# Attention and two mixtures on one core: the row maxima of two score steps taken off together, on four groups of 32 rows

## The chip, the cores and the metric

The kernel runs on one core of one Trainium2 chip. The metric is the device time of a run in microseconds (us), the median of several runs.

## The reference, cut to what matters

Three parts follow each other. Only the first, an attention over 32 heads (576 pooled queries, 1152 keys, head dimension 64), is touched:

```python
q_pool = q.reshape(B, H, S // 2, 2, D).mean(axis=3)
scores = scale * np.matmul(q_pool, k.transpose(0, 1, 3, 2))
scores = scores - np.max(scores, axis=-1, keepdims=True)
attn = np.exp(scores)
attn = attn / (np.sum(attn, axis=-1, keepdims=True) + 1e-09)
out = np.matmul(attn, v)
```

Its output, as 2304 tokens of 512 numbers, goes through a mixture of 8 experts (`_moe_ref`, with a balanced gate) and a second mixture over 32 slots (`_moe2_ref`). Inputs and outputs are float32.

## The kernel before, in words

The attention takes the heads in 16 pairs, one head in partitions 0 to 63 and the other in 64 to 127 (`side` 0 and 1), and each pair in two halves of 288 queries, so there are 32 halves, numbered n. It needs the scores twice.

- A natural piece (`natural`, L289 to L303, "N" below) has queries in partitions and 384 keys in the free dimension. It has three products (high and low parts of q and k), each for two sides: 6 matmuls at L301 of 64 rows by 116 columns, moving 384. VectorE takes the maximum over each piece (`maxima`, L496). There are 15 pieces to a pair, and they are made one pair ahead: 9 during a pair's even half and 6 during its odd half.
- A score step (`scores`, L305 to L319, "S" below) has 128 keys in partitions and the 288 queries of the half in the free dimension. It has the same three products for two sides (6 matmuls at L315, 64 rows by 128 columns, moving 288), and then the maxima taken off, with two more matmuls at L318: their weights `max_rows_of` are one in rows 0 and 1 of each side's 64 rows and zero elsewhere, and what they stream, `max_row`, holds the negated maximum there as a high and a low part. ScalarE takes the exponential of each step (L424). There are 9 steps to a half.

The two sides' matmuls lie on different rows of the array. In the trace they are a couple that starts at nearly the same time (x2 in the rows).

`row_phase` (L97 to L105) writes the order of a half: N S N S ..., and what is left over at its end (no N for the last pair, and S S S at the end of an odd half). After a half's row phase TensorE turns the next maxima (`turn_max`, L272), turns pieces of k or q of a later pair (`turn`, L254 to L260), and multiplies the exponentials with v (`times_v`, L327, 128 rows by 64 columns) while it also adds up the keys (`add_keys`, L286). Then comes the next half.

The products of N, S and `turn` go to four PSUM places of two banks, `ring[0]` to `ring[3]`. `FOURTH` gives place 3 to every fourth item of a row phase (index 2, 6, ...) but for its last three, and the others go round the first three places. Before TensorE writes into a place, `place` waits (L231 to L236) until its last content is read: by VectorE's maximum for N, by ScalarE's exponential for S, by VectorE's low part for `turn`. With the order N S N S the pieces N of a row phase use two places and the steps S the other two. Outside the row phases `ring[3]` is the accumulator of `times_v` and of L286; so the item of index 2 waits for ScalarE's copy of it (L430) and for VectorE's L477.

`columns` (L498 to L509) makes the negated maxima ready for turning once three (or two) tiles of queries are through: VectorE takes the minimum over the parts (L503), and writes the high part (L507) and the low part (L509) into columns 0 and 1 of each side's 64 in `neg_col`. Then VectorE adds the guard and inverts the sums (L477, L479), and splits what was turned (L466, or L469 and L471). GpSimd adds up the exponentials (L560, L563), pools q (L551), and multiplies with the inverse (L569). ScalarE also copies what was turned (L403 to L414) and the outputs.

Of the kernel before, what the change touches and what calls it, by code (L numbers as in the profile page):

```python
# [4 lines left out]
F32 = mybir.dt.float32  # L5
F32R = mybir.dt.float32r
ALU = mybir.AluOpType
# [3 lines left out]
P = 128  # L11
B, H, S, D = 4, 8, 1152, 64
# [4 lines left out]
KT = S // P  # L17
# [28 lines left out]
def attention(nc, q, k, v, ident, ident_zero, ident_ready, xraw, gate, gate_in, gate_made, ring, wring, w2_in, w2_turned, w2_kept, early_w2, prefetch):  # L46
# [10 lines left out]
    SH = SQ // 2  # L57
# [9 lines left out]
    KQ = 3  # L67
# [30 lines left out]
    def row_phase(n):  # L98

        made = [("nat", p, i) for p, i in nats_at(n)]  # L100
        steps = [("s", n // 2, KT * (n % 2) + j) for j in range(KT)]
        first = [steps.pop(0), ("turn", 1, 1)] if n == 0 else []
        mixed = [x for pair in zip(made, steps) for x in pair]
        both = min(len(made), len(steps))
        return first + mixed + made[both:] + steps[both:]  # L105

    EARLY_ORDER = [CHUNKS * t + c for c in range(CHUNKS) for t in range(FIRST_TILES)]
    W2_BEHIND = {2: [0], 4: [1], 6: [2], 8: [3, 4, 5]}
# [17 lines left out]
    with ctx:  # L126
# [10 lines left out]
        k_hi = [sb(f"k_hi{i}", [P, S], F32R) for i in range(KQ)]  # L137
        k_lo = [sb(f"k_lo{i}", [P, S], F32R) for i in range(KQ)]
        q_hi = [sb(f"q_hi{i}", [P, SQ], F32R) for i in range(KQ)]
        q_lo = [sb(f"q_lo{i}", [P, SQ], F32R) for i in range(KQ)]  # L140
        max_row = [sb(f"max_row{i}", [P, SQ], F32R) for i in range(2)]
        max_rows_of = sb("max_rows_of", [P, P], F32R)
        neg_part = [sb(f"neg_part{i}", [P, TILES, 2, CHUNKS]) for i in range(2)]
        neg_max = sb("neg_max", [P, TILES, 2])
        neg_col = sb("neg_col", [P, TILES, 2, D], F32R)
# [10 lines left out]
        consts = sem("consts")  # L156
# [3 lines left out]
        high = sem("high")  # L160
        low = sem("low")
        nat_made = sem("nat_made")
        max_done = sem("max_done")
        neg_step = sem("neg_step")
        col_made = sem("col_made")
        max_turned = sem("max_turned")
        row_kept = sem("row_kept")
        st_made = sem("st_made")
# [59 lines left out]
        def _(pe):  # L228
# [9 lines left out]
            def place(kind, p, n):  # L238

                for last in WAS[kind, p, n]:  # L240
                    read(*last)
                return buffer(kind, p, n)
# [59 lines left out]
                                         start=(m == 0), stop=(m == 2))  # L302
                last.then_inc(nat_made, 1)  # L303

            def scores(p, s):  # L305

                half, j = s // KT, s % KT
                if j == 0:
                    pe.wait_ge(row_kept, 2 * p + half + 1)
                to = place("s", p, s)  # L310
                keys, qs = slice(j * P, (j + 1) * P), slice(half * SH, (half + 1) * SH)
                for m, (a, b) in enumerate(((k_hi, q_hi), (k_hi, q_lo), (k_lo, q_hi))):
                    for side in range(2):
                        rows = slice(D * side, D * (side + 1))
                        pe.matmul(to[:, side, 0:SH], a[p % KQ][rows, keys], b[p % KQ][rows, qs], start=(m == 0), stop=False)  # L315
                for side in range(2):
                    rows = slice(D * side, D * (side + 1))
                    last = pe.matmul(to[:, side, 0:SH], max_rows_of[rows, :], max_row[p % 2][rows, qs], start=False, stop=True)  # L318
                last.then_inc(st_made, 1)  # L319

            def times_v(p, s):
                j, g = s % KT, STEPS * p + s
# [17 lines left out]
            def put(kind, p, n):  # L340
                if kind == "w2":
                    turn_w2(n)
                elif kind == "s":
                    scores(p, n)
                elif kind == "nat":
                    natural(p, n)
                else:
                    turn(p, n)
# [3 lines left out]
                put(kind, p, n)  # L352
            pe.wait_ge(w2_kept, EARLY_QUADS)
            turn_max(0, 0)
            pe.wait_ge(consts, 4)
            for n in range(LAST_HALF + 1):
                for at, (kind, a, i) in enumerate(row_phase(n)):
                    if at == 2 and n >= 1:
# [96 lines left out]
        def _(dve):  # L455
# [42 lines left out]
            def columns(p, i):  # L498

                t0, t1 = TURN_TILES[i]  # L500
                n = 2 * p + i
                dve.wait_ge(max_done, NAT_NUMBER[p, CHUNKS * t1 - 1] + 1)
                dve.tensor_reduce(neg_max[:, t0:t1, :], neg_part[p % 2][:, t0:t1, :, :], AX.X, ALU.min).then_inc(neg_step, 1)  # L503
                dve.wait_ge(neg_step, 2 * n + 1)
                if p >= 1:
                    dve.wait_ge(max_turned, n - 1)
                dve.tensor_copy(neg_col[:, t0:t1, :, 0], neg_max[:, t0:t1, :]).then_inc(neg_step, 1)  # L507
                dve.wait_ge(neg_step, 2 * n + 2)
                dve.tensor_tensor(neg_col[:, t0:t1, :, 1], neg_max[:, t0:t1, :], neg_col[:, t0:t1, :, 0].bitcast(F32), ALU.subtract).then_inc(col_made, 1)  # L509

            for i in range(2):
                dve.memset(neg_part[i][:, :, :, :], 0.0).then_inc(cleared, 1)
# [31 lines left out]
        @block.gpsimd  # L544
        def _(pool):
            def pool_q(p):
                if p >= 2:
                    pool.wait_ge(turned, turns(p - 2))
                pool.wait_ge(q_in[p % 2], 32 * (p // 2 + 1))
                pool.wait_ge(pooled, p)  # L550
                pool.tensor_tensor(q_sum[p % 2][:, :, :, :].rearrange("p j a d -> p a j d"), q_raw[p % 2][:, :, :, 0:D], q_raw[p % 2][:, :, :, D:2 * D], ALU.add).then_inc(pooled, 1)  # L551

            def add(p, s):

                g, n, j = STEPS * p + s, 2 * p + s // KT, s % KT
                pool.wait_ge(exp_done, g + 1)
                if j == 1:
                    if n >= 2:
                        pool.wait_ge(sum_made, n - 1)
                    pool.tensor_tensor(acc[n % 2][:, :, :], pt[(g - 1) % PTS][:, :, :], pt[g % PTS][:, :, :], ALU.add).then_inc(added, 1)  # L560
                else:
                    pool.wait_ge(added, (KT - 1) * n + j - 1)
                    pool.tensor_tensor(acc[n % 2][:, :, :], acc[n % 2][:, :, :], pt[g % PTS][:, :, :], ALU.add).then_inc(added, 1)  # L563

            def finish(n):
                p, half = n // 2, n % 2
                pool.wait_ge(inverted, n + 1)
                pool.wait_ge(o_kept, n + 1)
                pool.tensor_tensor(xraw[:, p, half * SH:(half + 1) * SH], o_sb[n % 2][:, :], inv[n % 2][:, :], ALU.mult).then_inc(x_done, 1)  # L569

            make_identity(nc, ident, ident_zero, ident_ready)
            pool.memset(ones_d[:, :], 1.0).then_inc(consts, 1)
            pool.memset(max_rows_of[:, :].bitcast(F32), 0.0).then_inc(consts, 1)
            pool.wait_ge(consts, 2)
            for side in range(2):
                pool.memset(max_rows_of[D * side:D * side + 2, :].bitcast(F32), 1.0).then_inc(consts, 1)
            pool.wait_ge(consts, 4)
            pool_q(1)
            for n in range(LAST_HALF + 1):
                p, half = n // 2, n % 2  # L580
                for j in range(1, KT):
                    if n < LAST_HALF:
                        add(p, KT * half + j)
                    if half == 0 and j == 4 and p + 2 < PAIRS:
                        pool_q(p + 2)
                if n >= 1:
                    finish(n - 1)
# [981 lines left out]
```

## Time and profile before

| what | value |
|---|---|
| median of 3 runs | 1760.02 us (1759.65 to 1761.26) |
| profiled execution, its time | 1759.83 us |
| its span | 1758.0 us |
| TensorE busy | 1701.5 us, 97% of the span |
| VectorE, ScalarE, GpSimd busy | 58%, 44%, 25% |
| attention, some 9 to 504 us | TensorE, with VectorE and GpSimd at 75 to 85% |
| mixtures, from some 510 us | TensorE, and GpSimd nearly idle |

The page gives the busy time of each engine and, in 40 slices of 44 us, its busy share in tenths. The attention ends in the twelfth slice. TensorE matmuls overlap: a matmul's duration runs until its last result, and the next one starts earlier. So in the rows the distance of two starts tells what a matmul costs, and not its duration.

### The profile page before, as it was taken

To read this page: it belongs to the slowest core of one execution; us is meant where nothing else is said; L and a number is where in the kernel's file an instruction comes from. 1 tells how busy PE (TensorE), PEld (TensorE's weight loads), DVE (VectorE), ACT (ScalarE), POOL (GpSimd) and SP (SyncE) were. 2 spreads that over 40 slices of the span, in tenths; PEclk is the share of its full clock that TensorE was granted. 3 is DMA by queue.
4 is the path that set the end of the run, shared out by engine and by line. 5 is a ranking of instruction groups with operands and counts; after the bars stand their busy time and mean duration, and the time that the engine had idled before them with its cause. 6 is when DMAs were issued, how large, how long until landed. Compare 5 with 4: busy or idle time off the path is not lost.

```text
span 1758.0 us, 31758 instructions
## 1 busy us (share of the span) xinstructions
PE 1701.5 (97%) x13225; PEld 1305.3 (74%) x13225; DVE 1022.1 (58%) x1299; ACT 775.0 (44%) x1156; POOL 430.7 (25%) x327
## 2 busy tenths in 40 slices
PE   7999999999999999999999999999999999999875
PEld 6888888888866877777777777777777777777433
DVE  6878787878744555555555555555555555555201
ACT  3444444444456444444444444454444444544101
POOL 3788888888840000000000000000000000000000
PEclk9999999999999999999999999999999999999997
DMA  9531222322035444444444444443434434454998
GB/s 277 166 81 43 71 53 56 68 42 55 15 120 195 161 148 144 136 151 132 144 145 132 148 140 139 138 142 134 146 133 152 146 132 144 162 189 154 384 421 343
DMA packets 158815, 258.57 MB, mean 147 GB/s; under 512 B 46721, under 2 KB 65153, under 8 KB 152577
## 3 DMA queue, kind: packets, MB, share of 16 engines
q1 hardware_dynamic: 158672, 256.54, 44.4%
q8 instruction: 106, 1.74, 0.4%
q14 instruction: 37, 0.29, 0.1%
HBM read 251.79 MB, written 9.96 MB: 149 GB/s over the span
## 4 chain that ended last, share of the span: by engine, by line
PE 61%; DMA 5%; ACT 2%; DVE 2%; issue 1%; SPq 0%; DVEq 0%
PE ring L1017 44%; PE ring L1027 7%; PE ring L1039 4%; PE ring L1074 4%; DMA wring<-in_moe_w_dram 2%; DMA xraw<-in_moe_w_dram 1%; DVE w_lo L1306 1%; DMA h_t<-in_moe_w_dram 1%; ACT w_hi L1202 1%; PE ring L929 1%; PE ring L940 1%; PE ring L1125 1%; DMA out_dram<-wring 0%; ACT hring L1209 0%; ACT x_split L1194 0%
## 5 line engine op out<-in xcount | busy, mean ns | idle before, releaser
L1017 PE MATMUL ring<-w_hi,x_split 128*128 128x512 f32 x2304 | 790.8, 404 | 3.3 <-DVE w_lo L1306 2.5
L1017 PEld LDWEIGHTS ring<-w_hi,x_split 128*128 128x128 f32 x2304 | 432.8, 188 | 116.7 <-issue 24.6
L1017 PE MATMUL ring<-w_lo,x_split 128*128 128x512 f32 x1152 | 449.9, 391 | 0.0
L1306 DVE TENSOR_TENSOR w_lo<-w_raw,w_hi 128x1024 fp32r<-128x1024 f32 x288 | 356.6, 1239 | 155.5 <-ACT w_hi L1202 155.5
L1247 ACT ACTIVATE wring<-ring,pw 128x512 f32<-128x512 f32 x218 | 150.1, 689 | 435.5 <-PE ring L1017 435.5
L1348 DVE COPY h_t<-ring 128x512 f32<-128x512 f32 x288 | 199.1, 691 | 236.6 <-PE ring L1027 236.5
L563 POOL TENSOR_TENSOR acc<-acc,pt 128x576 f32<-128x576 f32 x217 | 307.7, 1418 | 30.3 <-POOL acc L563 0.9
L1202 ACT ACTIVATE w_hi<-w_raw 128x1024 fp32r<-128x1024 f32 x288 | 302.6, 1051 | 0.0
L1486 POOL TENSOR_TENSOR x_split<-xraw,x_split 128x512 fp32r<-128x512 f32 (+1 forms) x20 | 23.6, 1186 | 980.5 <-ACT x_split L1194 980.5
L496 DVE TENSOR_REDUCE neg_part<-ring 116x2 f32<-116x768 f32 (+1 forms) x240 | 229.2, 958 | 44.5 <-PE ring L301 25.3
L1017 PEld LDWEIGHTS ring<-w_lo,x_split 128*128 128x128 f32 x1152 | 217.5, 189 | 37.9
L424 ACT ACTIVATE pt<-ring 128x576 f32<-128x576 f32 x288 | 181.7, 655 | 108.3 <-PE ring L318 105.0
L327 PE MATMUL ring<-pt,v_raw 128*64 128x288 f32 x1152 | 152.3, 409 | 0.0
L1027 PE MATMUL ring<-ident,wring 128*128 128x128 f32 x872 | 130.3, 271 | 0.4 <-ACT wring L1247 0.4
L1027 PEld LDWEIGHTS ring<-ident,wring 128*128 128x128 f32 x872 | 108.0, 139 | 28.6 <-issue 0.6
L327 PEld LDWEIGHTS ring<-pt,v_raw 128*64 128x64 f32 x1152 | 79.8, 137 | 56.1 <-issue 2.9
L1247 ACT ACTIVATE hring<-ring,pw 128x512 f32<-128x512 f32 x70 | 48.2, 689 | 135.5 <-PE ring L1017 135.5
L301 PE MATMUL ring<-k_hi,q_hi 64*116 64x384 f32 (+1 forms) x480 | 85.5, 352 | 3.0 <-DVE neg_part L496 3.0
L315 PE MATMUL ring<-q_hi,k_hi 64*128 64x288 f32 x576 | 85.7, 294 | 1.3 <-issue 1.2
L315 PE MATMUL ring<-q_lo,k_hi 64*128 64x288 f32 x576 | 85.0, 291 | 0.0
L315 PE MATMUL ring<-q_hi,k_lo 64*128 64x288 f32 x576 | 84.9, 291 | 0.0
L318 PE MATMUL ring<-max_row,max_rows_of 64*128 64x288 f32 x576 | 84.8, 291 | 0.0
(201 smaller groups left out, 1683.8 us busy)
## 6 DMA issues: line engine op xcount, KB each, us to landing
w_raw<-in_moe_w_dram SPq DMA_DIRECT2D x288, 512.0 KB, 3.5
wring<-in_moe_w_dram SPq DMA_DIRECT2D x37, 1024.0 KB, 11.7
q_raw<-in_q_dram SPq DMA_DIRECT2D x32, 288.0 KB, 5.9
v_raw<-in_v_dram SPq DMA_DIRECT2D x16, 576.0 KB, 4.7
xraw<-in_moe_w_dram SPq DMA_DIRECT2D x9, 1024.0 KB, 18.2
k_raw<-in_k_dram SPq DMA_DIRECT2D x30, 288.0 KB, 7.2
hring<-in_moe_w_dram SPq DMA_DIRECT2D x6, 1024.0 KB, 22.9
out_dram<-wring SPq DMA_DIRECT2D x9, 512.0 KB, 4.2
```

The lines of the kernel that those rows point to most:

```text
L301: last = pe.matmul(to[0:TQ[t], side, 0:SC], a[p % KQ][rows, Q0[t]:Q0[t] + TQ[t]], b[p % KQ][rows, c * SC:(c + 1) * SC], start=(m == 0), st ...
L315: pe.matmul(to[:, side, 0:SH], a[p % KQ][rows, keys], b[p % KQ][rows, qs], start=(m == 0), stop=False)
L327: last = pe.matmul(pv[D * side:D * (side + 1), 0:SH], v_raw[p % 2][:, side, j, :], pt[g % PTS][:, side, :], start=(j == 0), stop=(j == KT ...
L424: act.activation(pt[g % PTS][:, :, :], buffer("s", p, s)[:, :, 0:SH], ACT.Exp).then_inc(exp_done, 1)
L496: dve.tensor_reduce(neg_part[p % 2][0:TQ[t], t, :, c], buffer("nat", p, n)[0:TQ[t], :, 0:SC], AX.X, ALU.max, negate=True).then_inc(max_don ...
L563: pool.tensor_tensor(acc[n % 2][:, :, :], acc[n % 2][:, :, :], pt[g % PTS][:, :, :], ALU.add).then_inc(added, 1)
L1017: last = pe.matmul(h_ps[n % 3][:, :], a[:, k, toks], w[:, k, :], start=(k == 0 and m == 0), stop=(k == DK - 1 and m == 2))
L1027: last = pe.transpose(t_ps[n % 2][:, j * P:(j + 1) * P], h_slot(n)[:, j * P:(j + 1) * P], ident[:, :])
L1202: act.activation(w1_hi[v % 2][:, 2 * c:2 * c + 2, :], w1_raw[:, 2 * (p % RAWS):2 * (p % RAWS) + 2, :], ACT.Copy).then_inc(w_high, 1)
L1247: act.activation(h_slot(n), h_ps[n % 3][:, :], ACT.Relu, scale=pw[:, t, u // HALVES:u // HALVES + 1]).then_inc(h_kept, 1)
L1306: dve.tensor_tensor(w1_lo[v % 2][:, 2 * c:2 * c + 2, :], w1_raw[:, 2 * (p % RAWS):2 * (p % RAWS) + 2, :], w1_hi[v % 2][:, 2 * c:2 * c + 2, ...
L1348: dve.tensor_copy(h_t[:, v % TURNED, :, i * P:(i + 1) * P], t_ps[n % 2][:, :].rearrange("p (j n) -> p j n", j=FB)).then_inc(t_kept, 1)
```

## The change

- In `row_phase`, two pieces N and then two steps S follow each other: N N S S N N S S .... Of these four the first S has index 2, so place 3 now goes to steps and not to pieces. A row phase's pieces N still go to two places and its steps to two.
- `steps_of` joins the steps that stand next to each other by twos; 9 steps of a half give four pairs and one single step, in all halves 128 pairs and 32 singles.
- `scores` takes such a pair: three products of the first step, then four matmuls of 32 rows that take off the maxima of both steps, and then the three products of the second, which now add to the maxima. Before these four, it waits for the place of the second step. The maxima of the first step use rows 0 to 31 and 64 to 95, those of the second 32 to 63 and 96 to 127. A single step has two matmuls of 32 rows.
- `columns` writes the high and the low part twice, in columns 0, 1, 32 and 33 of each side, and `max_rows_of` is one in rows 0, 1, 32, 33, 64, 65, 96 and 97 (two more memsets at the start).

```diff
--- before.py
+++ after.py
@@ -100,9 +100,22 @@
         made = [("nat", p, i) for p, i in nats_at(n)]
         steps = [("s", n // 2, KT * (n % 2) + j) for j in range(KT)]
         first = [steps.pop(0), ("turn", 1, 1)] if n == 0 else []
-        mixed = [x for pair in zip(made, steps) for x in pair]
-        both = min(len(made), len(steps))
-        return first + mixed + made[both:] + steps[both:]
+        mixed = []
+        while made or steps:
+            mixed += made[:2] + steps[:2]
+            made, steps = made[2:], steps[2:]
+        return first + mixed
+
+    def steps_of(n):
+
+        row, out = row_phase(n), []
+        for i, x in enumerate(row):
+            if x[0] == "s":
+                if i > 0 and row[i - 1][0] == "s" and len(out[-1]) == 1:
+                    out[-1].append(x[2])
+                else:
+                    out.append([x[2]])
+        return out
 
     EARLY_ORDER = [CHUNKS * t + c for c in range(CHUNKS) for t in range(FIRST_TILES)]
     W2_BEHIND = {2: [0], 4: [1], 6: [2], 8: [3, 4, 5]}
@@ -302,21 +315,35 @@
                                          start=(m == 0), stop=(m == 2))
                 last.then_inc(nat_made, 1)
 
-            def scores(p, s):
-
-                half, j = s // KT, s % KT
-                if j == 0:
+            def scores(p, steps):
+
+
+                half = steps[0] // KT
+                qs = slice(half * SH, (half + 1) * SH)
+
+                def products(s, to, is_last):
+                    keys = slice(s % KT * P, (s % KT + 1) * P)
+                    for m, (a, b) in enumerate(((k_hi, q_hi), (k_hi, q_lo), (k_lo, q_hi))):
+                        for side in range(2):
+                            rows = slice(D * side, D * (side + 1))
+                            last = pe.matmul(to[:, side, 0:SH], a[p % KQ][rows, keys], b[p % KQ][rows, qs], start=(m == 0 and not is_last), stop=(m == 2 and is_last))
+                    return last
+
+                if steps[0] % KT == 0:
                     pe.wait_ge(row_kept, 2 * p + half + 1)
-                to = place("s", p, s)
-                keys, qs = slice(j * P, (j + 1) * P), slice(half * SH, (half + 1) * SH)
-                for m, (a, b) in enumerate(((k_hi, q_hi), (k_hi, q_lo), (k_lo, q_hi))):
+                to = [place("s", p, steps[0])]
+                products(steps[0], to[0], False)
+                if len(steps) == 2:
+                    to.append(place("s", p, steps[1]))
+                for i in range(len(steps)):
                     for side in range(2):
-                        rows = slice(D * side, D * (side + 1))
-                        pe.matmul(to[:, side, 0:SH], a[p % KQ][rows, keys], b[p % KQ][rows, qs], start=(m == 0), stop=False)
-                for side in range(2):
-                    rows = slice(D * side, D * (side + 1))
-                    last = pe.matmul(to[:, side, 0:SH], max_rows_of[rows, :], max_row[p % 2][rows, qs], start=False, stop=True)
-                last.then_inc(st_made, 1)
+                        at = D * side + D // 2 * i
+                        rows = slice(at, at + D // 2)
+                        last = pe.matmul(to[i][:, side, 0:SH], max_rows_of[rows, :], max_row[p % 2][rows, qs], start=(i == 1), stop=(i == 0))
+                    if i == 0:
+                        last.then_inc(st_made, 1)
+                if len(steps) == 2:
+                    products(steps[1], to[1], True).then_inc(st_made, 1)
 
             def times_v(p, s):
                 j, g = s % KT, STEPS * p + s
@@ -341,7 +368,9 @@
                 if kind == "w2":
                     turn_w2(n)
                 elif kind == "s":
-                    scores(p, n)
+                    for steps in steps_of(n // KT + 2 * p):
+                        if steps[0] == n:
+                            scores(p, steps)
                 elif kind == "nat":
                     natural(p, n)
                 else:
@@ -352,7 +381,7 @@
                 put(kind, p, n)
             pe.wait_ge(w2_kept, EARLY_QUADS)
             turn_max(0, 0)
-            pe.wait_ge(consts, 4)
+            pe.wait_ge(consts, 6)
             for n in range(LAST_HALF + 1):
                 for at, (kind, a, i) in enumerate(row_phase(n)):
                     if at == 2 and n >= 1:
@@ -504,9 +533,11 @@
                 dve.wait_ge(neg_step, 2 * n + 1)
                 if p >= 1:
                     dve.wait_ge(max_turned, n - 1)
-                dve.tensor_copy(neg_col[:, t0:t1, :, 0], neg_max[:, t0:t1, :]).then_inc(neg_step, 1)
+                twice = neg_max[:, t0:t1, :].unsqueeze(3).broadcast_to([P, t1 - t0, 2, 2])
+                high, low = (neg_col[:, t0:t1, :, :].rearrange("p t a (b d) -> p t a b d", b=2)[:, :, :, :, i] for i in range(2))
+                dve.tensor_copy(high, twice).then_inc(neg_step, 1)
                 dve.wait_ge(neg_step, 2 * n + 2)
-                dve.tensor_tensor(neg_col[:, t0:t1, :, 1], neg_max[:, t0:t1, :], neg_col[:, t0:t1, :, 0].bitcast(F32), ALU.subtract).then_inc(col_made, 1)
+                dve.tensor_tensor(low, twice, high.bitcast(F32), ALU.subtract).then_inc(col_made, 1)
 
             for i in range(2):
                 dve.memset(neg_part[i][:, :, :, :], 0.0).then_inc(cleared, 1)
@@ -572,9 +603,9 @@
             pool.memset(ones_d[:, :], 1.0).then_inc(consts, 1)
             pool.memset(max_rows_of[:, :].bitcast(F32), 0.0).then_inc(consts, 1)
             pool.wait_ge(consts, 2)
-            for side in range(2):
-                pool.memset(max_rows_of[D * side:D * side + 2, :].bitcast(F32), 1.0).then_inc(consts, 1)
-            pool.wait_ge(consts, 4)
+            for at in range(0, P, D // 2):
+                pool.memset(max_rows_of[at:at + 2, :].bitcast(F32), 1.0).then_inc(consts, 1)
+            pool.wait_ge(consts, 6)
             pool_q(1)
             for n in range(LAST_HALF + 1):
                 p, half = n // 2, n % 2
```

## Rows read from the trace of the kernel before

**Rows 1.** The page: busy time, and the clock line of its 40 slices.

```profile
PE 1701.5 (97%) x13225; PEld 1305.3 (74%) x13225; DVE 1022.1 (58%) x1299; ACT 775.0 (44%) x1156; POOL 430.7 (25%) x327
...
PEclk9999999999999999999999999999999999999997
```

**Rows 2.** Busy time in stretches (start:end us, engines, clock, DMA share, GB/s).

```profile
213.40:229.30 15.90, 15.90 (x178) 13.36 (x176) 13.92 (x16) 7.57 (x12) 13.90 (x11) 1.00 0.53 112
```

**Rows 3.** Timeline of TensorE, N S N in an even half, then S S (start, length).

```profile
213.46 0.43 PE L301 MATMUL ring<-k_hi,q_hi 64*116 64x384 f32 x2
213.73 0.34 PE L301 MATMUL ring<-k_hi,q_lo 64*116 64x384 f32 x2
...
214.62 0.34 PE L301 MATMUL ring<-k_hi,q_hi 64*116 64x384 f32 x2
...
215.15 0.29 PE L315 MATMUL ring<-q_hi,k_hi 64*128 64x288 f32 x2
...
215.67 0.34 PE L301 MATMUL ring<-k_hi,q_hi 64*116 64x384 f32 x2
...
205.56 0.30 PE L318 MATMUL ring<-max_row,max_rows_of 64*128 64x288 f32 x2
...
205.83 0.29 PE L315 MATMUL ring<-q_lo,k_hi 64*128 64x288 f32 x2
...
206.10 0.30 PE L318 MATMUL ring<-max_row,max_rows_of 64*128 64x288 f32 x2
```

**Rows 4.** The same, where TensorE goes over to 128 rows.

```profile
207.16 0.29 PE L318 MATMUL ring<-max_row,max_rows_of 64*128 64x288 f32 x2
207.38 0.52 PE L272 MATMUL ring<-ident,neg_col 116*128 116x116 f32 x3
```

**Rows 5.** The same, from 128 rows back to 64, in half 30.

```profile
209.94 0.66 PE L327 MATMUL ring<-pt,v_raw 128*64 128x288 f32 x4
...
482.97 0.41 PE L327 MATMUL ring<-pt,v_raw 128*64 128x288 f32 x2
483.32 0.40 PE L315 MATMUL ring<-q_hi,k_hi 64*128 64x288 f32 x2
483.56 0.30 PE L315 MATMUL ring<-q_lo,k_hi 64*128 64x288 f32 x2
```

**Rows 6.** The only matmuls of 32 rows that use four row groups (L1184).

```profile
1741.40 0.40 PE L1184 MATMUL ring<-hring,xraw 32*128 32x128 f32 x4 [0.40 <-ACT hring L1293]
...
1741.40 0.52 PE L1184 MATMUL ring<-hring,xraw 32*128 32x128 f32 x8 [0.40 <-ACT hring L1293]
...
1741.40 0.64 PE L1184 MATMUL ring<-hring,xraw 32*128 32x128 f32 x12 [0.40 <-ACT hring L1293]
```

**Rows 7.** Timeline of VectorE in an even half, and at 34.5 us.

```profile
214.29 9.41 DVE L496 TENSOR_REDUCE neg_part<-ring 116x2 f32<-116x768 f32 x9 [0.88 <-PE ring L301]
...
223.94 0.62 DVE L507 CAST neg_col<-neg_max 128x6 fp32r<-128x6 f32 x1
224.60 1.32 DVE L509 TENSOR_TENSOR neg_col<-neg_max,neg_col 128x6 fp32r<-128x6 f32 x1
226.10 0.46 DVE L477 TENSOR_SCALAR inv<-ring 128x288 f32<-128x288 f32 x1 [0.18 <-PE ring L286]
...
230.21 0.96 DVE L496 TENSOR_REDUCE neg_part<-ring 116x2 f32<-116x768 f32 x1 [0.58 <-PE ring L301]
...
34.50 1.81 DVE L496 TENSOR_REDUCE neg_part<-ring 116x2 f32<-116x768 f32 x2
```

**Rows 8.** Timeline of GpSimd over the same even half.

```profile
222.71 1.83 POOL L551 TENSOR_TENSOR q_sum<-q_raw 96x768 f32<-96x768 f32 x1
224.49 6.10 POOL L563 TENSOR_TENSOR acc<-acc,pt 128x576 f32<-128x576 f32 x4
```

**Rows 9.** Waits of 40 to 460 us (engine, tile, line, releaser; total, times, longest).

```profile
PE ring L301 <- DVE neg_part L496: 1.1, 1, 1.1
```

**Rows 10.** TensorE after the wait in half 0.

```profile
36.37 0.43 PE L301 MATMUL ring<-k_hi,q_hi 64*116 64x384 f32 x2 [1.82 <-DVE neg_part L496]
```

## The prediction

> **What bounds the kernel now.** I read the page first. TensorE is busy 97% of the span, and its granted clock is in the top tenth in nearly every slice, the higher of its levels, 2.4 GHz [rows 1]. Then busy time in stretches: in one even half of the attention (213.4 to 229.3) TensorE is busy for all of 15.9 us, VectorE and GpSimd for 13.9 each, ScalarE for 7.6 [rows 2]. So TensorE sets the pace here, and VectorE and GpSimd have 2.0 us to spare in the worst halves. Then the timeline of TensorE. A piece N starts at 214.62, the S behind it at 215.15 and the next N at 215.67: 0.53 and 0.52 us [rows 3]. Where steps follow each other, the maxima of one start at 205.56 and those of the next at 206.10, 0.54 us for four couples of matmuls; a couple costs 0.13 [rows 3]. Last the waits: from 40 to 460 us TensorE's matmuls of a piece waited for a maximum of VectorE once, 1.1 us [rows 9]. Its time there is the sum of its own instructions, and what the change does to that sum arrives in full.
>
> **What is removed.** In a pair of steps two couples that take off the maxima become four matmuls side by side, if these cost what one couple costs. That four of 32 rows do run side by side is seen once: four last 0.40 us, eight 0.52 and twelve 0.64, so 0.12 for each further four [rows 6]; these stream 128 columns in plain float32. Taken for 288 columns at a couple's price, a pair saves 0.13 us: 128 x 0.13 = 16.8 us. A pair's eight couples become seven groups; nothing else leaves.
>
> **What is added on TensorE: two changes of shape in each pair.** Now all of N and S have 64 rows, and TensorE changes shape only at the end of a row phase and at the end of the products with v. After the change each pair goes from 64 rows to 32 and back. No row shows 64 beside 32, but every change of shape that the timeline has costs time:
> - From 64 rows to 128, the first start comes 0.22 us after the last couple, not 0.13: 0.09 more [rows 4].
> - From 128 x 64 back to 64 rows, the first start comes 0.35 us after the last couple (482.97 to 483.32), where two such couples lie 0.25 apart (0.66 for two, 0.41 for one): 0.10 more [rows 5]. And the second couple comes 0.24 after the first, not 0.13: another 0.11 [rows 5]. No wait is in it.
>
> I read it so: with a change of shape the next matmul waits until the last one has almost left the array, and the weights for the second can't be loaded behind the first. For 64 to 32 I take 0.09, since it too leaves the 64-row shape. For 32 to 64 I take 0.10 and 0.11, since it too enters it. That is 0.30 for a pair. Bounds: 0.18 if only the two waits are paid and no second couple is late, 0.41 if the group of 32 pays 0.11 of its own, as the second couple of [rows 5] does. Below nothing is excluded, as no row shows a shape changed for less than no change; that it costs nothing at all is a rival. Net for a pair: 0.30 - 0.13 = +0.17, with ends +0.05 and +0.28. For 128 pairs: +21.8 us, with ends +6 and +36.
>
> The single step, the ninth of each half, saves nothing. It goes to 32 rows (0.09), and behind it nearly always comes `turn_max` or the products with v, where the shape changes today too. 32 x 0.09 = 2.9 us; in half 1 one piece N follows, 0.2 more. Together +3.1.
>
> The Trainium skill has a rule for this: "TensorEngine Tiling (Array Packing)", Key Properties, says that changing the tiling mode, not just the tile, drains TensorE, and it counts 64 rows and 32 rows as two modes. By that rule the two changes are paid in each pair and the sum is the one below; the trace's rows for other shapes agree with it (0.09 and 0.10 on leaving). The page "TensorE: Matmul & The Clock Gate", Part 3, names only the row groups that an instruction uses and lets different groups overlap, with no word of a mode. By that the four would simply join in and the sum would be that of the first rival below; no row here tells between the two for 64 and 32.
>
> **What is moved: N N S S.** Pieces N still have two places, but now they come by twos, so the fourth N needs the maximum of the second sooner. Count from the first N's start. A first piece after the products with v starts at 213.46 and its maximum at 214.29, 0.83 later; its second couple comes after 0.27 and not the usual 0.17, so 0.73 for an undisturbed piece [rows 3, 7]. VectorE's next maximum starts 0.85 behind it when it is ready (two take 1.81, one 0.96), at 1.58, and it ends at 2.54 [rows 7]. The fourth N could start at 2 x 1.05 + 0.17 + 0.53 = 2.80. That is 0.26 later, so no wait. This cover is made of the very cost above: with changes of shape for free the fourth N would be ready at 2.50, and wait. The steps have ScalarE behind them, busy less than half of the time [rows 2]; the items of index 2 wait for L430 and L477, which are over when the first N of the half starts plus 1.05. I count nothing. Before the four maxima TensorE also waits for the second step's place, 0.4 us sooner than before; behind that wait stand the products of that step and the next N. The place's last exponential or maximum is two items and more away: nothing.
>
> **VectorE, GpSimd and ScalarE.** L507 and L509 write 12 numbers for 6, 8 for 4. Their time isn't the numbers: 0.62 and 1.32 us at 223.94 and 224.60, and both end within 0.03 us of the end of a GpSimd add or pooling (222.71 + 1.83, 224.49 to some 225.9) [rows 7, 8]. So it is a wait for GpSimd, and the numbers add under 0.02 us. Behind it L477 had 0.18 us idle and the next half's first maximum 0.58 [rows 7]: 0.76 us of cover. Were that gone by 0.5 us in each of 15 even halves, it would be 7 us at most, and less by what covers the fourth N. As halves get longer, GpSimd is further on at that moment, and I put it at nothing. Memsets at the start: TensorE's first step waits for the maxima anyway; nothing. No DMA is moved.
>
> **Where waits give something back.** In half 0 TensorE waits 1.82 us for a maximum [rows 10], and in half 1 it has a wait too, 1.1 us [rows 9]. Up to 0.7 us of added work in each is hidden there: -1.5 at most, 0 at least; I take -1.0.
>
> **Sum.** +21.8 + 3.1 - 1.0 = +23.9 us. The profiled execution had 1759.83 us, 0.2 below the median of the runs shown. From the second decimals the term of a pair is a little high (0.13 stands for 0.133), 0.5 us for 128 of them. I forecast 1783.4 us.
>
> **Rivals.**
> - *Shapes of 64 and 32 rows change for free.* For it: no row shows that pair of shapes. Against it: every other change costs 0.09 or more. Then a pair saves 0.13, but the fourth N is ready at 2.50 and may start at 2.54 plus some 0.05, and it starts slowly (0.10), which with N's first pair early every other time takes about half of the gain back. 7 groups N N S S in each of 15 pairs of halves keep 0.06, the 23 other pairs all of 0.13: -6.3 - 3.0 = -9, so 1751 us; without any wait -17, so 1743. It is the side that is not slower; it decides where two changes together cost less than 0.13 us.
> - *Only the waits of the changes, no late second couple.* 128 x 0.05 + 3 = +9: 1769 us. For it: no row shows how soon weights can be loaded behind a group of 32 rows. Against it: the entry to 64 rows from another shape shows 0.11 [rows 5].
> - *The four don't run side by side* when they stream at the faster rate, or the first two hold up the last two. A pair then saves nothing: +17 on top, 1800 us. For it: the only row with four is another type and shorter. Against it: that row.
> - *VectorE comes late* by GpSimd's adds: up to +7, 1790.
>
> **Chances.** Forecast 0.74 (its own range 1773 to 1799, VectorE's rival in it), waits alone 0.07, free 0.10, not side by side 0.06, else 0.03. The range from 1768 to 1800 takes in the first, the second and half of the fourth. Faster by over 0.2% (3.5 us, about what a measurement of this kernel can tell from no change) 0.10; within 0.2% 0.03; slower 0.87.
>
> **What would show it.** In the changed kernel's timeline the four at L318's place start within 0.02 us of each other, some 0.22 after the products; the next products 0.23 after them; the second couple 0.24 after the first. A group N N S S lasts 2.27 us, against 2.11. An even and an odd half together grow by some 1.5 us (8 x 0.17 + 2 x 0.09), and the mixtures keep their time to 1 us. If the four start 0.13 after the products, and the products 0.13 after them, the first rival holds, and "PE ring L301 <- DVE neg_part" must have grown. If VectorE's lateness counts, those waits stand there although the changes are paid.

## The result and the profile after

| | before | after |
|---|---|---|
| median | 1760.06 us (1759.65 to 1761.26) | 1797.41 us (1795.48 to 1798.52) |
| profiled execution | 1759.83 us, span 1758.0 | 1796.52 us, span 1794.7 |

The ratio is 1.021 (95% interval 1.0197 to 1.0223): the change makes the kernel 37.3 us slower. I had forecast 1783.4 us, 23.4 more, with a range to 1800. The side, the cause and the range were right; the size that I forecast was 63% of what came.

The page after (lines that answer to [rows 1]), and the busy time of one even half (answering to [rows 2]; columns as there):

```profile
PE 1742.0 (97%) x13225; PEld 1303.5 (73%) x13225; DVE 1012.1 (56%) x1299; ACT 774.0 (43%) x1156; POOL 429.6 (24%) x329
...
PEclk9999999999999999999999999999999999999997
```

```profile
226.60:243.80 17.20, 17.20 (x180) 13.24 (x178) 13.19 (x17) 7.34 (x12) 13.96 (x11) 1.00 0.51 104
```

TensorE is still busy for all of the half, but the half is 17.2 us long. VectorE and GpSimd are busy for 13.2 and 14.0 us of it, so they now have over 3 us to spare.

Timeline of TensorE, one group N N S S in an even half (start, length):

```profile
229.23 0.30 PE L329 MATMUL ring<-q_hi,k_lo 64*128 64x288 f32 x2
229.46 0.40 PE L342 MATMUL ring<-max_row,max_rows_of 32*128 32x288 f32 x4
229.79 0.40 PE L329 MATMUL ring<-q_hi,k_hi 64*128 64x288 f32 x2
230.03 0.29 PE L329 MATMUL ring<-q_lo,k_hi 64*128 64x288 f32 x2
...
230.29 0.34 PE L314 MATMUL ring<-k_hi,q_hi 64*116 64x384 f32 x2
...
232.67 0.34 PE L314 MATMUL ring<-k_hi,q_hi 64*116 64x384 f32 x2
```

The group goes from the N at 230.29 to the N at 232.67, 2.38 us, where two N S took 2.11 [rows 3]. The four matmuls of 32 rows (229.46) start together, 0.23 after the products at 229.23, and the next products come 0.33 behind them, at 229.79; their second couple comes another 0.24 later. Without a change of shape each of these distances is 0.13.

The weight loads (PEld) of the same stretch show where a part of this goes:

```profile
229.10 0.20 PEld L329 LDWEIGHTS ring<-q_hi,k_lo 64*128 64x128 f32 x2
229.46 0.19 PEld L342 LDWEIGHTS ring<-max_row,max_rows_of 32*128 32x128 f32 x4 [0.16 <-issue]
229.79 0.19 PEld L329 LDWEIGHTS ring<-q_hi,k_hi 64*128 64x128 f32 x2
229.90 0.19 PEld L329 LDWEIGHTS ring<-q_lo,k_hi 64*128 64x128 f32 x2
```

The weights of the products at 229.23 began to load at 229.10, 0.13 ahead, while the couple before was running. Those of the group of 32 rows and of the first products behind it begin at 229.46 and 229.79, when their own matmuls start, so here nothing is loaded ahead across a change of shape. The next couple's load then begins 0.11 after that (229.90), and its matmuls 0.13 behind the load, which makes the 0.24.

Where no N lies between, in half 30: the group of four in four pairs that follow each other, and then the single step and what follows it:

```profile
520.46 0.40 PE L342 MATMUL ring<-max_row,max_rows_of 32*128 32x288 f32 x4
...
521.78 0.40 PE L342 MATMUL ring<-max_row,max_rows_of 32*128 32x288 f32 x4
...
523.11 0.40 PE L342 MATMUL ring<-max_row,max_rows_of 32*128 32x288 f32 x4
...
524.43 0.41 PE L342 MATMUL ring<-max_row,max_rows_of 32*128 32x288 f32 x4
...
525.53 0.29 PE L329 MATMUL ring<-q_hi,k_lo 64*128 64x288 f32 x2
525.75 0.40 PE L342 MATMUL ring<-max_row,max_rows_of 32*128 32x288 f32 x2
526.08 0.41 PE L285 MATMUL ring<-ident,neg_col 116*128 116x116 f32 x2
```

A pair lasts 1.32 us (524.43 - 520.46 is 3.97 for three), two steps before 1.07. The single step's maxima come 0.22 after its products, and `turn_max` (L285 here) comes 0.33 behind them.

Waits of 40 to 460 us (engine, tile, line, releaser; total, times, longest):

```profile
PEld ring L342 <- issue: 20.5, 126, 0.2
...
PE ring L314 <- DVE neg_part L525: 1.5, 1, 1.5
```

The second row answers to [rows 9]: TensorE's matmuls of pieces wait for a maximum once, as before. The first row is new. It is idle time of the weight loads alone, up to 0.2 us before a group of 32 rows, and the profile shows no other engine that they wait for.

The length of the halves, from one of ScalarE's copies of the accumulator (once in a half) to the next, for all kernels of this study. "First" is the start of the first copy.

| kernel | first | even | odd | half 30 | half 31 | median less before |
|---|---|---|---|---|---|---|
| before | 44.5 | 15.94 | 14.21 | 10.34 | 10.00 | |
| after | 44.9 | 17.20 | 15.42 | 11.55 | 11.24 | +37.3 |
| e1_order | 46.2 | 16.08 | 14.31 | 10.33 | 9.97 | +5.9 |
| e2_seven | 46.6 | 15.82 | 14.18 | 10.32 | 9.99 | +2.1 |
| e3_single64 | 47.5 | 16.99 | 15.23 | 11.35 | 11.03 | +32.9 |
| e4_twice32 | 44.9 | 17.70 | 16.01 | 12.10 | 11.77 | +53.9 |
| e5_each32 | 45.7 | 19.13 | 17.47 | 13.63 | 13.28 | +97.0 |
| e6_high_only | 41.8 | 15.94 | 14.21 | 10.34 | 10.00 | -4.6 |

Each of these halves, with pieces N or without, grew by 1.21 to 1.26 us; half 1 grew by 1.6. The mixtures kept their time: from their first transposes to the end it is 1246.7 us in both traces.

### The profile page after: what moved, and what is told of

Its sections match the earlier page's. It is cut to its first block, busy times and chain, and to the rows that moved or that the text cites. A ratio compares the mean times of both kernels' runs of the same rounds, so it can differ in the third digit from the quotient of the medians.

```text
span 1794.7 us, 31759 instructions
## 1 busy us (share of the span) xinstructions
PE 1742.0 (97%) x13225; PEld 1303.5 (73%) x13225; DVE 1012.1 (56%) x1299; ACT 774.0 (43%) x1156; POOL 429.6 (24%) x329
## 4 chain that ended last, share of the span: by engine, by line
PE 60%; DMA 5%; ACT 2%; DVE 2%; issue 1%; DVEq 0%; SPq 0%
PE ring L1048 43%; PE ring L1058 6%; PE ring L1070 4%; PE ring L1105 4%; DMA wring<-in_moe_w_dram 3%; PE ring L960 1%; DVE w_lo L1337 1%; DMA h_t<-in_moe_w_dram 1%; ACT w_hi L1233 1%; PE ring L971 1%; PE ring L1156 1%; DMA out_dram<-wring 0%; ACT x_split L1225 0%; PE ring L1081 0%; ACT hring L1240 0%
## 5 line engine op out<-in xcount | busy, mean ns | idle before, releaser
L525 DVE TENSOR_REDUCE neg_part<-ring 116x2 f32<-116x768 f32 (+1 forms) x240 | 219.6, 954 | 75.4 <-PE ring L314 75.1
L329 PE MATMUL ring<-q_hi,k_hi 64*128 64x288 f32 x576 | 99.2, 341 | 0.6 <-issue 0.6
L314 PE MATMUL ring<-k_hi,q_hi 64*116 64x384 f32 (+1 forms) x480 | 85.1, 351 | 3.8 <-DVE neg_part L525 3.7
L314 PE MATMUL ring<-k_hi,q_lo 64*116 64x384 f32 (+1 forms) x480 | 81.3, 335 | 0.0
```

The costliest lines, as they stand in the source:

```text
L314: last = pe.matmul(to[0:TQ[t], side, 0:SC], a[p % KQ][rows, Q0[t]:Q0[t] + TQ[t]], b[p % KQ][rows, c * SC:(c + 1) * SC], start=(m == 0), st ...
L329: last = pe.matmul(to[:, side, 0:SH], a[p % KQ][rows, keys], b[p % KQ][rows, qs], start=(m == 0 and not is_last), stop=(m == 2 and is_last))
L525: dve.tensor_reduce(neg_part[p % 2][0:TQ[t], t, :, c], buffer("nat", p, n)[0:TQ[t], :, 0:SC], AX.X, ALU.max, negate=True).then_inc(max_don ...
```

## Experiments

### e1_order: the order alone

```diff
-        mixed = [x for pair in zip(made, steps) for x in pair]
-        both = min(len(made), len(steps))
-        return first + mixed + made[both:] + steps[both:]
+        mixed = []
+        while made or steps:
+            mixed += made[:2] + steps[:2]
+            made, steps = made[2:], steps[2:]
+        return first + mixed
```

> The kernel before with nothing but the new order of a row phase (N N S S, and so place 3 for steps); the maxima stay as couples of 64 rows behind each step. Theory: the whole loss is the changes of shape, and the order by itself costs nothing: a group N N S S keeps its 2.11 us, the fourth N is ready at 2.64 and its place is free at 2.54, so 1760 us (1758 to 1762), and the wait of TensorE for maxima in the steady halves stays absent. Rival: the order (VectorE's maxima come in twos, the steps use place 3) carries the 13 us by which my sum was too small: 1773 us, with waits of L301 for neg_part in many halves.

Measured: 1765.47 us, before on the same chip 1759.60, ratio 1.0031 (1.0019 to 1.0042). Neither value. Timeline of TensorE in a steady even half, from a group's last step over its third and fourth N (L303):

```profile
218.87 0.29 PE L317 MATMUL ring<-q_lo,k_hi 64*128 64x288 f32 x2
...
219.26 0.34 PE L303 MATMUL ring<-k_hi,q_hi 64*116 64x384 f32 x2
219.44 0.34 PE L303 MATMUL ring<-k_hi,q_lo 64*116 64x384 f32 x2
219.61 0.34 PE L303 MATMUL ring<-k_lo,q_hi 64*116 64x384 f32 x2
219.79 0.39 PE L303 MATMUL ring<-k_hi,q_hi 64*116 64x384 f32 x2
220.02 0.34 PE L303 MATMUL ring<-k_hi,q_lo 64*116 64x384 f32 x2
```

The third N has its couples 0.18 and 0.17 apart. The fourth starts at 219.79 in time, but its second couple comes after 0.23 and not 0.17. Its place came free at 219.69, when VectorE's maximum of the second N ended, and its weights began to load at 219.75:

```profile
219.75 0.18 PEld L303 LDWEIGHTS ring<-k_hi,q_hi 64*116 64x116 f32 x2
```

That is 0.04 us ahead of the matmul and not 0.13 or more: just in time for the matmul, and too late for its weights to be loaded fully ahead. It happens mainly in every other group. A half is 0.14 (even) or 0.10 us (odd) longer, some 3.5 us from half 2 on. The rest is at the two ends of the attention: the first copy is 1.7 us later, half 1 is 0.6 longer, and 0.9 comes behind the last copy. Part of that is the wait for the maximum in half 0, which takes longer than in [rows 10]:

```profile
37.58 0.44 PE L303 MATMUL ring<-k_hi,q_hi 64*116 64x384 f32 x2 [2.54 <-DVE neg_part L498]
```

So the order isn't free: I had counted a margin of 0.10 us between the place and the fourth N as enough, and it isn't. But in the changed kernel it costs nothing in the steady halves, since there the two changes of shape come between and the margin is wide: the second couple of each N that follows an N or an S comes after 0.17 to 0.18 us there. The rival, that the order carries the missing 13 us, falls.

### e2_seven: seven couples, and no change of shape

```diff
-                            last = pe.matmul(to[:, side, 0:SH], a[p % KQ][rows, keys], b[p % KQ][rows, qs], start=(m == 0 and not is_last), stop=(m == 2 and is_last))
+                            last = pe.matmul(to[:, side, 0:SH], a[p % KQ][rows, keys], b[p % KQ][rows, qs], start=(m == 0), stop=(m == 2 and is_last))
...
-                for i in range(len(steps)):
-                    for side in range(2):
-                        at = D * side + D // 2 * i
-                        rows = slice(at, at + D // 2)
-                        last = pe.matmul(to[i][:, side, 0:SH], max_rows_of[rows, :], max_row[p % 2][rows, qs], start=(i == 1), stop=(i == 0))
-                    if i == 0:
-                        last.then_inc(st_made, 1)
+                for side in range(2):
+                    rows = slice(D * side, D * (side + 1))
+                    last = pe.matmul(to[0][:, side, 0:SH], max_rows_of[rows, :], max_row[p % 2][rows, qs], start=False, stop=True)
+                last.then_inc(st_made, 1)
```

> The changed kernel, but the maxima of a pair's first step and of a single step are taken off by one couple of 64 rows, and those of a pair's second step are not taken off at all (that part of the computation is left out). So a pair has seven couples and no change of shape: what the change would do if shapes changed for free. Theory (my first rival): 16.8 us are saved on TensorE, but the fourth N of a group waits for VectorE's maximum, and about half is given back: 1751 us, with waits of L314's piece for neg_part in nearly every group. Rival: the place is free in time, and all arrives: 1743 us, no such waits.

Measured: 1761.67 us, before 1759.60, ratio 1.0010 (1.0000 to 1.0019): no gain at all, against 1751 and 1743. Timeline of TensorE, third and fourth N (L314) of a group in an even half, then waits of 60 to 480 us:

```profile
218.90 0.34 PE L314 MATMUL ring<-k_hi,q_hi 64*116 64x384 f32 x2
219.08 0.34 PE L314 MATMUL ring<-k_hi,q_lo 64*116 64x384 f32 x2
219.25 0.34 PE L314 MATMUL ring<-k_lo,q_hi 64*116 64x384 f32 x2
219.54 0.44 PE L314 MATMUL ring<-k_hi,q_hi 64*116 64x384 f32 x2
219.81 0.34 PE L314 MATMUL ring<-k_hi,q_lo 64*116 64x384 f32 x2
...
PEld ring L314 <- DVE neg_part L522: 11.7, 43, 0.3
...
PEld ring L285 <- ACT pt L450: 4.8, 29, 0.3
PEld ring L340 <- DVE neg_part L522: 4.1, 14, 0.3
```

The fourth N starts 0.29 after the third's last couple and not 0.17, and its second couple comes after 0.27 and not 0.17: a wait of 0.11, and 0.10 for weights that weren't loaded ahead. This is every other group, as the prediction had it (the expectation above said nearly every group), and in an even half it takes 0.42 of the 0.53 us that four couples less are worth; 15.82 against 15.94 is what is left. In odd halves TensorE also waits for places at the row phase's end (the waits of L340 for a maximum and of L285 for an exponential), and 0.02 us are left. In halves 30 and 31, with no N, nothing is left either (10.32 and 9.99): ScalarE's exponentials set the pace there. In half 30 the nine of them follow each other with no gap, here and then in the kernel before, and take the same time in both:

```profile
486.16 5.05 ACT L450 ACTIVATE pt<-ring 128x576 f32<-128x576 f32 x9 [0.30 <-PE ring L340]
```

```profile
484.15 5.00 ACT L424 ACTIVATE pt<-ring 128x576 f32<-128x576 f32 x9 [0.31 <-PE ring L318]
```

With the first copy 2.1 us later and half 1 2.0 us longer, the sum comes out above the kernel before. So even if shapes changed for free, this order with these places would have brought nothing: what stands behind TensorE doesn't free the places sooner. Whether another order, or another share of the four places, would keep the gain was not tried.

### e3_single64: the single step keeps 64 rows

```diff
...
+                if len(steps) == 1:
+                    for side in range(2):
+                        rows = slice(D * side, D * (side + 1))
+                        last = pe.matmul(to[0][:, side, 0:SH], max_rows_one[rows, :], max_row[p % 2][rows, qs], start=False, stop=True)
+                    last.then_inc(st_made, 1)
-                for i in range(len(steps)):
+                for i in range(len(steps) if len(steps) == 2 else 0):
...
```

`max_rows_one` is a second tile of weights with ones in rows 0, 1, 64 and 65.

> The changed kernel, but the single step of each half takes off its maxima with one couple of 64 rows, as before the change; the pairs stay on 32 rows. Theory A (every change of shape costs 0.09 until its first start and another 0.10 at the first group behind it, and this is paid even if another change follows): the trace after shows 0.22 into the 32 rows and 0.325 out of them, 0.19 more than before for a single step: 31 x 0.19 + 0.3 = 6.2 us less, 1791.2 us. Theory B (as I put it in the prediction, a single step costs only 0.09 more): 2.9 us less, 1794.5 us.

Measured: 1792.46 us, 32.9 over before (1759.60); after is 37.3 over its own. The halves became 0.21 (even) and 0.19 (odd) shorter, half 30 by 0.20: theory A's 0.19, and not 0.09. The median alone (1790.07 to 1794.40 in four runs) would not tell 1791.2 from 1794.5; the halves do. Half 30's end in the timeline:

```profile
522.73 0.29 PE L330 MATMUL ring<-q_hi,k_lo 64*128 64x288 f32 x2
522.87 0.29 PE L342 MATMUL ring<-max_row,max_rows_one 64*128 64x288 f32 x2
523.08 0.41 PE L286 MATMUL ring<-ident,neg_col 116*128 116x116 f32 x2
```

From the last products to `turn_max` it is 0.35 us, where the changed kernel takes 0.55 (525.53 to 526.08). Over 31 halves this is 6.2 us, and in the traces the time from the first copy to the last is 5.8 shorter. The difference of the medians is 4.4. The profiled execution loses 2.6 us before the first copy: in the stretch from 34 to 48 us the granted clock is 0.76 in this trace and 1.00 in that of after, with a wait of 2.2 us in half 0 in both. It loses another 1.0 behind the last copy, and it was the slowest of the four runs, so its ends don't add up to the median.

### e4_twice32: the group of four, twice

```diff
-                for i in range(len(steps)):
-                    for side in range(2):
...
-                        last = pe.matmul(to[i][:, side, 0:SH], max_rows_of[rows, :], max_row[p % 2][rows, qs], start=(i == 1), stop=(i == 0))
...
+                for again in range(2 if len(steps) == 2 else 1):
+                    for i in range(len(steps)):
+                        for side in range(2):
...
+                            first, final = again == 0, again == len(steps) - 1
+                            last = pe.matmul(to[i][:, side, 0:SH], max_rows_of[rows, :], max_row[p % 2][rows, qs], start=(i == 1 and first), stop=(i == 0 and final))
...
```

> The changed kernel with the group of four matmuls of 32 rows done twice in each pair (the maxima are taken off twice, so the scores are wrong by the maxima). It tells why the way out of 32 rows takes 0.325 us. Both theories give one group more at about 0.13, 128 x 0.13 = 17 us, 1814 us; they differ in the distances of starts. Theory A, the first group after any change loads its weights late: first four to second four 0.235, second four to the products 0.22. Theory B, 32 rows are slow to leave: 0.13 and 0.325. If four matmuls of 32 rows were slow in themselves: 0.235 and 0.325, and 1827 us.

Measured: 1813.50 us, 53.9 over before, 16.6 more than the change. Timeline in an even half; the eight matmuls of 32 rows are one row:

```profile
240.10 0.30 PE L329 MATMUL ring<-q_hi,k_lo 64*128 64x288 f32 x2
240.32 0.54 PE L344 MATMUL ring<-max_row,max_rows_of 32*128 32x288 f32 x8
240.79 0.40 PE L329 MATMUL ring<-q_hi,k_hi 64*128 64x288 f32 x2
241.02 0.29 PE L329 MATMUL ring<-q_lo,k_hi 64*128 64x288 f32 x2
```

From the last products to the first four it is 0.22, and from there to the next products 0.47 for two groups. The single starts, which the merged row hides, are 240.32, 240.56 and 240.79: 0.24 between the two groups and 0.23 from the second to the products. So a first group behind a change of shape holds up what follows by 0.10, be it one of its own shape (0.24 for 0.13) or another (0.33 for 0.22), and 32 rows are left as fast as 64. The time fits both theories; the distances settle it: theory A holds, B falls.

### e5_each32: 32 rows for each step, two matmuls

```diff
-                    rows = slice(D * side, D * (side + 1))
+                    rows = slice(D * side, D * side + D // 2)
                     last = pe.matmul(to[:, side, 0:SH], max_rows_of[rows, :], max_row[p % 2][rows, qs], start=False, stop=True)
```

> The kernel before, in its old order N S N S, but each step takes off its maxima with two matmuls of the first 32 rows of each side (where the high and low parts stand), instead of 64. It has as many matmuls as before, of the same streams; only their rows change. Theory A (each change of shape costs 0.09 until its first start and 0.10 at the first group behind, whatever the group is): 0.22 in, 0.325 out, 0.235 for the second couple, 0.385 more per step where N or S follows (256 steps) and 0.19 where turn_max or the products with v follow (32): 98.6 + 6.1 = +105 us, less some 2 hidden by waits of the start and the end, 1863 us. Rival (it is the four side by side, on four banks, that are slow to leave): two of them leave in 0.23, 0.29 per step, +75, 1835 us.

Measured: 1857.13 us, before 1760.09, ratio 1.0552 (1.0537 to 1.0566), +97.0. Timeline of TensorE, a step and the N behind it:

```profile
251.13 0.30 PE L315 MATMUL ring<-q_hi,k_lo 64*128 64x288 f32 x2
251.36 0.40 PE L318 MATMUL ring<-max_row,max_rows_of 32*128 32x288 f32 x2
251.68 0.43 PE L301 MATMUL ring<-k_hi,q_hi 64*116 64x384 f32 x2
251.95 0.34 PE L301 MATMUL ring<-k_hi,q_lo 64*116 64x384 f32 x2
```

In 0.23, out 0.32, and 0.27 to N's second couple, where it is 0.13, 0.13 and 0.17 to 0.18 otherwise. From the medians of all steps this is 0.09 + 0.19 + 0.09, some 0.38 per step, and 8 x 0.38 + 0.19 = 3.2 us a half, as the halves show (3.19 and 3.26). Two matmuls of 32 rows leave as late as four (in the median 0.33 here and 0.33 to 0.34 after), so it is not the four, it is the shape. The 8 us short of 105 lie mostly at the two ends of the attention, where waits take time in: the first copy is 1.2 us later instead of 3.3, half 1 is 1.9 longer instead of 3.3, and behind the last copy 2.1 come back. The even halves, 3.19 instead of 3.27, make another 1.

### e6_high_only: a version that is faster than both

```diff
-                dve.wait_ge(neg_step, 2 * n + 1)
+                dve.wait_ge(neg_step, n + 1)
                 if p >= 1:
                     dve.wait_ge(max_turned, n - 1)
-                dve.tensor_copy(neg_col[:, t0:t1, :, 0], neg_max[:, t0:t1, :]).then_inc(neg_step, 1)
-                dve.wait_ge(neg_step, 2 * n + 2)
-                dve.tensor_tensor(neg_col[:, t0:t1, :, 1], neg_max[:, t0:t1, :], neg_col[:, t0:t1, :, 0].bitcast(F32), ALU.subtract).then_inc(col_made, 1)
+                dve.tensor_copy(neg_col[:, t0:t1, :, 0], neg_max[:, t0:t1, :]).then_inc(col_made, 1)
```

> The kernel before, with its 64-row couples and its order, but the maxima are taken off as their high part alone: the subtraction that makes the low part (L509) is left out, and column 1 of neg_col stays zero. What is taken off a query's scores is then the maximum rounded, the same for all keys, so the quotient of the softmax is the same. The subtraction is where VectorE waits for GpSimd (1.32 us in even halves, 1.76 in half 0), and the waits of TensorE in halves 0 and 1 (2.0 and 1.2 us) stand behind it. Theory: those two waits shrink by 1.3 to 1.7 each and the clock does not fall after the first, -3 to -4 us, 1756 us; the steady halves keep their 15.94 and 14.21 us, since TensorE sets their pace. Rival: VectorE waits for GpSimd in its next instruction instead, or the steady halves move too: 1760 us, or under 1754.

Measured: 1755.49 us, before 1760.09, ratio 0.9975 (0.9965 to 0.9986): 4.6 us faster than before and 42 faster than after. The steady halves are the same to 0.01 us, and 4.0 us of it lie in half 0 and half 1: the first copy comes 2.7 us earlier and half 1 is 1.3 us shorter. Busy time from 34 to 48 us (columns as in [rows 2]), of this kernel and then of before:

```profile
34.00:48.00 14.00, 13.98 (x152) 11.20 (x151) 9.27 (x12) 6.04 (x10) 9.71 (x8) 1.00 1.19 444
```

```profile
34.00:48.00 14.00, 12.18 (x108) 8.85 (x106) 7.96 (x9) 3.92 (x7) 6.61 (x6) 0.88 1.15 437
```

TensorE has 13.98 us of 14 instead of 12.18, and the clock stays at its full level. The wait for a maximum that [rows 10] shows (1.82 us) is gone. How much of the gain is the wait and how much the clock, this run doesn't separate.

## Why the prediction was right or wrong

**What bounds it** held: TensorE's own sum is the pace, and VectorE and GpSimd cost nothing in the steady halves.

**What is removed** held: the four start within 0.02 us and take a couple's place.

**Two changes of shape in each pair** is the step that was mis-sized, with the right mechanism. I took 0.09 to enter 32 rows (measured 0.09), 0.10 to leave (measured 0.20) and 0.11 for the products' second couple (measured 0.10 to 0.11). I had seen in [rows 5] that the group behind a change holds up what follows it by 0.11, but charged this once, at the products, and put the same charge for the group of 32 only into the upper bound. It is paid behind each change, even where the next thing is another change (e4). So a pair costs 0.39 - 0.13 = +0.26, not +0.17: 128 x 0.26 = 33 us for my 21.8. That was my upper end, 36, but for 3, so the range held because its upper end had the missing charge in it.

**The single step** had the same gap: 0.19 (e3), not 0.09, and 31 x 0.19 and 0.4 for half 1's, 6.3 us for my 3.1.

**What is moved.** That no wait for a place comes held in the changed kernel. The margin was read too finely: with 0.10 us the weights of the fourth N are late already (e1), since they are loaded before its matmul starts. Behind the cost of the changes this doesn't show.

**VectorE, GpSimd and ScalarE** held. Timeline of VectorE after, at an even half's end (answering to [rows 7]):

```profile
239.37 1.37 DVE L538 CAST neg_col<-neg_max 128x12 fp32r<-128x12 f32 x1
240.77 0.18 DVE L540 TENSOR_TENSOR neg_col<-neg_max,neg_col 128x12 fp32r<-128x12 f32 x1
241.72 0.46 DVE L506 TENSOR_SCALAR inv<-ring 128x288 f32<-128x288 f32 x1 [0.77 <-PE ring L299]
```

The copy, now of 12 numbers, takes 1.37 and the subtraction 0.18: 1.55 together for 1.94. The copy now ends (240.74) where a GpSimd add ends, so the wait for GpSimd fell on the other of the two. L506 had 0.77 us idle before it instead of 0.18.

**Where waits give something back.** I took -1.0 from half 0 and half 1 and nothing at the end. The first copy is 0.4 us later instead of 1.2, with the granted clock at 1.00 in 34 to 48 us where it was 0.88. The prediction had no term for the clock, and how much of the 0.8 it gave back no run separates. Half 1 is 1.6 longer, and with the new order alone it was 0.6 longer (e1). What I missed lies at the attention's end. TensorE waits there for VectorE's and GpSimd's last work, and it waits less when it comes later. The gate's first matmuls and L299 after, and before:

```profile
542.67 0.69 PE L405 MATMUL ring<-xraw,gate 128*32 128x288 f32 x8
543.29 0.71 PE L299 MATMUL ring<-acc,ones_d 128*64 128x288 f32 x4
```

```profile
503.66 0.69 PE L376 MATMUL ring<-xraw,gate 128*32 128x288 f32 x8
505.56 0.71 PE L286 MATMUL ring<-acc,ones_d 128*64 128x288 f32 x4 [1.21 <-DVE inv L477]
```

L299 starts 0.62 us after the gate's matmuls, where it was 1.90: 1.3 us. Another 1.0 comes back behind it, 2.3 in all from the last copy on.

**Sum.** 38.6 us from the first copy to the last (31 halves of 1.21; 0.06 more in each even half, which I can't place; half 1 as said), + 0.4 before, - 2.3 behind: 36.7, the difference of the two spans.

**The rivals.** That shapes change for free is ruled out by the timeline; and its price was wrong too. At 1751 it had the wait of every other group right, though it takes 0.42 of the 0.53 us of an even half and not half of them, but not the ends of the row phases, ScalarE's pace in halves 30 and 31, nor the start (e2). "The waits alone" and "not side by side" fall by the timeline as well.

The Trainium skill's rule ("TensorEngine Tiling (Array Packing)", Key Properties, a change of tiling mode drains TensorE) is now shown for 64 and 32 rows too: 0.09 us in, and 32 rows are left 0.22 to 0.23 behind a group that isn't the first. The other 0.10 is no part of that rule: by the PEld rows the weights of a group behind a change begin to load when its matmuls start, and those of the next group 0.11 later.

## What to carry to other kernels

Packing small matmuls side by side on fewer rows has to earn back two changes of the shape in which the array is used: here one visit to 32 rows cost 0.39 us, three couples of 288 columns, to save one. A longer stay on 32 rows, one that saves more couples for each visit, was not tried. Before taking work off the engine that sets the pace, give the pieces behind it somewhere to go: with two places each, TensorE lost 0.42 of the 0.53 us that it saved in an even half, and the rest at the start (e2). And price each first group behind a change by itself, not each change.

## What the runs showed of the hardware that I had not expected

- A group of matmuls behind a change of shape holds up the next by 0.10 us, and this adds to the 0.09 of the next change (0.33 out of a lone group of 32 rows, 0.23 out of a second one).
- A place that, by the prediction's count, comes free 0.1 us before its matmul is already late: the weights, loaded ahead otherwise, cost some 0.05 us (e1), and 0.10 if there is a wait (e2).
- Leaving out a subtraction of a few numbers on VectorE, which took 1.76 us in half 0 and 1.32 in even halves, was worth 4.6 us of 1760 (e6), with the waits behind it gone and the granted clock of 34 to 48 us at 1.00 instead of 0.88. In e3 the clock of this stretch was 0.76 with a wait of 2.2 us in half 0, and in after and e4_twice32 it was 1.00 with waits of 2.2 and 1.9. What makes it fall I can't tell from these runs.
